# Value means read from tiles of two heads and all tokens, in pieces of 1536 bytes, outside the ring of query and key tiles

### What does this kernel compute?

```python
def _attn_ref(q, k, v):
    block, window = (32, 16)
    k_sum = k.reshape(B, H, nb, block, D).max(axis=3)
    v_sum = v.reshape(B, H, nb, block, D).mean(axis=3)
    ...
    scores_all = np.concatenate([scores_l_m, scores_s], axis=-1)
    ...
    v_all = np.concatenate([v, v_sum], axis=2)
    return np.matmul(a, v_all)

def _moe_ref(x, w_gate, w_val, w_out):      # x 1536x512, w_gate and w_val 512x1536
    g = x @ w_gate
    silu = g * (1.0 / (1.0 + np.exp(-g)))
    return silu * (x @ w_val) @ w_out

def _moe2_ref(x, w_in, w_out, a, b):        # w_in 512x2048, w_out 2048x512
    h = x @ w_in
    ...                                     # a rational function g of h, P(h) / Q(h)
    return g @ w_out
```

### What does the change do?

A tile for the means now holds 768 tokens of two heads: a partition takes 6 neighbouring tokens of a head, which is one piece of 6 x 64 x 4 = 1536 bytes where it was 512. There are 8 such tiles (4 to a batch) in place of 6, each with a semaphore and a place of its own in the last third of columns of `gv_raw`. The first four are loaded with no wait, behind the first q and k tiles. The ring carries only q and k tiles. `avg` has 6 slices of 24 columns in place of 3, and TensorE sums two heads at a time over 6 slices: 24 matmuls to a batch, as before. Three of the four tiles of batch 1 are used at g = 11 and the last at g = 12.

```diff
--- before.py
+++ after.py
@@ -68,6 +68,8 @@
     HP = KT
     assert 2 * D == P and KEYS <= P and NG % 2 == 0 and S % TQ == 0
     GT = TILE // TQ
+    RUN = S // P
+    assert S == RUN * P and RUN % 2 == 0 and 2 * HP == H and B * HP == 2 * KT
     assert NG % GT == 0
     assert FT1 % 2 == 0 and FT2 % 2 == 0 and FT2 - 2 - FT1 == 2
 
@@ -135,7 +137,7 @@
         ones = sb("ones", [P, TQ], BF16)
         logs = sb("logs", [P, NS], BF16)
         masks = sb("masks", [P, 3, KEYS], BF16)
-        avg = sb("avg", [P, NTILE, NS])
+        avg = sb("avg", [P, RUN, NS])
         bias = sb("bias", [P, 3, HP])
         total = sb("total", [P, 3, HP])
         inv = sb("inv", [P, 3, HP])
@@ -176,9 +178,12 @@
...
         W_PARTS = [(0, 2 * P), (2 * P, F1 // 2), (F1 // 2, F1)]
         W1O_PARTS = [(0, 2), (2, 4), (4, FT1)]
         assert all(lo % (2 * P) == 0 for lo, _ in W_PARTS)
+        last_part = slice(*W_PARTS[-1])
+        v_tile = [gv_raw[:, n, last_part].rearrange("p (h r d) -> p h r d", h=2, r=RUN) for n in range(B * HP)]
         ident_ready = sem("ident_ready")
         idle_ready = sem("idle_ready")
         win_ready = sem("win_ready")
@@ -187,6 +192,7 @@
         const_step = sem("const_step")
         nat_in = [sem(f"nat_in{i}") for i in range(NAT)]
         v_in = [sem(f"v_in{i}") for i in range(VS)]
+        v_tile_in = [sem(f"v_tile_in{n}") for n in range(B * HP)]
         qk_ready = sem("qk_ready")
         k_copied = sem("k_copied")
         k_odd_copied = sem("k_odd_copied")
@@ -264,10 +270,10 @@
         WEIGHTS_BEHIND = [14, 15, 21, 23]
 
         FIRST_TURNS = [("k", n) for n in range(NTILE)] + [("q", 0)]
-        START = FIRST_TURNS + [("v", n) for n in range(NTILE)]
+        START = FIRST_TURNS + [("v", j) for j in range(HP)]
 
         def halves(kind, n):
-            return [(kind, *divmod(n, NTILE), r) for r in range(2)]
+            return [(kind, *divmod(n, HP if kind == "v" else NTILE), r) for r in range(2)]
 
         def halves_at(g):
             if g < 0:
@@ -284,13 +290,13 @@
             if b + 1 < B:
                 found += [("k", b + 1, *divmod(m, 2)) for m, step in enumerate(K_STEPS) if step == i]
                 if i == NG - 1:
-                    found += [x for n in range(NTILE - 1) for x in halves("v", (b + 1) * NTILE + n)]
+                    found += [x for j in range(HP - 1) for x in halves("v", (b + 1) * HP + j)]
             if b > 0 and i == 0:
-                found += halves("v", (b + 1) * NTILE - 1)
+                found += halves("v", (b + 1) * HP - 1)
             return found
 
         order = [(g, half) for g in range(-1, N_G) for half in halves_at(g)]
-        tiles = [half[:3] for _, half in order if half[3] == 0]
+        tiles = [half[:3] for _, half in order if half[3] == 0 and half[0] != "v"]
         number = {tile: m for m, tile in enumerate(tiles)}
         last_use = {half[:3]: g for g, half in order}
         first_use = {half[:3]: g for g, half in reversed(order)}
@@ -301,8 +307,7 @@
 
         def nat_read(m):
 
-            kind, b, t = tile = tiles[m]
-            return (v_summed, NK * b + 2 * t + 2) if kind == "v" else (qk_ready, turned[(*tile, 1)] + 1)
+            return qk_ready, turned[(*tiles[m], 1)] + 1
 
         def by_parity(kind, b, t):
 
@@ -328,13 +333,18 @@
                 kind, b, t = tiles[m]
                 if m >= NAT:
                     sp.wait_ge(*nat_read(m - NAT))
-                rows = {"q": q, "k": k, "v": v}[kind][b, :, t * TILE:(t + 1) * TILE, :]
+                rows = {"q": q, "k": k}[kind][b, :, t * TILE:(t + 1) * TILE, :]
                 if by_parity(kind, b, t):
                     sp.dma_start(split_nat[m % NAT], rows.rearrange("h (p r) d -> p r h d", r=2)
                                  ).then_inc(nat_in[m % NAT], 16)
                 else:
                     sp.dma_start(nat[m % NAT].rearrange("p h r d -> p h (r d)"),
                                  rows.rearrange("h (p r) d -> p h (r d)", r=2)).then_inc(nat_in[m % NAT], 16)
+
+            def load_means(n):
+                b, t = divmod(n, HP)
+                sp.dma_start(v_tile[n].rearrange("p h r d -> p h (r d)"),
+                             v[b, 2 * t:2 * t + 2].rearrange("h (p r) d -> p h (r d)", r=RUN)).then_inc(v_tile_in[n], 16)
 
             def load_values(g):
                 b, i = divmod(g, NG)
@@ -370,12 +380,15 @@
 
                 return max(free, need - (4 if what == "tile" else 3)), need, what, n
 
-            loads = [by_need(-2 if m < NAT else last_use[tiles[m - NAT]], first_use[tiles[m]], "tile", m)
+            loads = [by_need(-2 if m < NAT else max(last_use[tiles[m - NAT]], -1), first_use[tiles[m]], "tile", m)
                      for m in range(len(tiles))]
+            loads += [(-2 if n < HP else NG - 6 + n % HP, 0 if n < HP else NG, "means", n) for n in range(B * HP)]
             loads += [by_need(max(g - VS + 1, -1), g + 1, "values", g) for g in range(N_G)]
             for _, _, what, n in sorted(loads, key=lambda load: (load[0], load[1], load[2] == "tile", load[3])):
                 if what == "tile":
                     load_tile(n)
+                elif what == "means":
+                    load_means(n)
                 else:
                     load_values(n)
                     if n in WEIGHTS_BEHIND:
@@ -432,7 +445,7 @@
                                         pattern=[[-1, TK]], channel_multiplier=1).then_inc(const_step, 1)
                 steps += 1
             nc.gpsimd.affine_select(out=avg[:], in_=avg[:], compare_op=ALU.is_ge, fill=0.0, base=0,
-                                    pattern=[[P, NTILE], [-BLOCK // 2, NS]], channel_multiplier=1).then_inc(const_step, 1)
+                                    pattern=[[1, RUN], [-BLOCK, NS]], channel_multiplier=RUN).then_inc(const_step, 1)
             steps += 1
             pool.wait_ge(const_step, steps)
             for i, off in enumerate((0, WINDOW, 2 * WINDOW)):
@@ -440,8 +453,8 @@
                 nc.gpsimd.affine_select(out=m, in_=m, compare_op=ALU.is_ge, fill=NEG, base=WINDOW - 1 - off,
                                         pattern=[[1, TK]], channel_multiplier=-1).then_inc(const_step, 1)
                 steps += 1
-            nc.gpsimd.affine_select(out=avg[:], in_=avg[:], compare_op=ALU.is_ge, fill=0.0, base=BLOCK // 2 - 1,
-                                    pattern=[[-P, NTILE], [BLOCK // 2, NS]], channel_multiplier=-1).then_inc(const_step, 1)
+            nc.gpsimd.affine_select(out=avg[:], in_=avg[:], compare_op=ALU.is_ge, fill=0.0, base=BLOCK - 1,
+                                    pattern=[[-1, RUN], [BLOCK, NS]], channel_multiplier=-RUN).then_inc(const_step, 1)
             nc.gpsimd.memset(masks[0:TQ, :, TK:KEYS], log_parts[0]).then_inc(const_step, 1)
             steps += 2
             for side in range(2):
@@ -591,7 +604,7 @@
 
             def copy_value_sums(g):
                 b = g // NG
-                act.wait_ge(v_summed, NK * (b + 1))
+                act.wait_ge(v_summed, 2 * HP * (b + 1))
                 if b:
                     act.wait_ge(o_ready, g - VS + 1)
                 for j in range(HP // 2, HP):
@@ -852,7 +865,7 @@
             def copy_value_sums(g):
 
                 b = g // NG
-                dve.wait_ge(v_summed, NK * (b + 1))
+                dve.wait_ge(v_summed, 2 * HP * (b + 1))
                 if b:
                     dve.wait_ge(o_ready, g - VS + 1)
                 for j in range(HP // 2):
@@ -1011,22 +1024,24 @@
 
             def use_half(half):
                 kind, b, t, r = half
-                m = number[kind, b, t]
-                slot = nat[m % NAT]
-                if r == 0:
-                    pe.wait_ge(nat_in[m % NAT], 16 * (m // NAT + 1))
                 if kind == "v":
                     n = bank_of[kind, b, 0, 0]
+                    if r == 0:
+                        pe.wait_ge(v_tile_in[b * HP + t], 16)
                 else:
                     n = bank_of[half]
+                    m = number[kind, b, t]
+                    slot = nat[m % NAT]
+                    if r == 0:
+                        pe.wait_ge(nat_in[m % NAT], 16 * (m // NAT + 1))
                 if half in bank_of and bank_before[n] is not None:
                     for signal in bank_copied(bank_before[n]):
                         pe.wait_ge(*signal)
                 if kind == "v":
 
-                    for j in range(HP):
-                        last = mm(vs_part(n, j), avg[:, t, :], slot[:, 2 * j:2 * j + 2, r, :], start=(t + r == 0),
-                                  stop=(t == NTILE - 1 and r == 1))
+                    for i in range(r * RUN // 2, (r + 1) * RUN // 2):
+                        last = mm(vs_part(n, t), avg[:, i, :], v_tile[b * HP + t][:, :, i, :], start=(i == 0),
+                                  stop=(i == RUN - 1))
                     last.then_inc(v_summed, 1)
                     return
                 for h in range(HP):
```

### What does the profiler show before the change?

How to read it: one execution, slowest core, us unless ns; L and a number is a source line. 1 busy time by engine, 2 the same in 40 slices (tenths; PEclk the granted TensorE clock), 3 DMA queues, 4 the chain that set the end, 5 groups by cost and what they waited for, 6 DMA issues and landing times.

```text
span 635.5 us, 10290 instructions
## 1 busy us (share of the span) xinstructions
PE 623.9 (98%) x3718; PEld 510.6 (80%) x3719; DVE 384.3 (60%) x597; ACT 355.3 (56%) x723; POOL 361.7 (57%) x304
## 2 busy tenths in 40 slices
PE   7889999999999999999999999999999999999998
PEld 4777788888888888888888887888888888888886
DVE  4788642222242222242222269999889898888886
ACT  5988732222232222232222378877887777887775
POOL 4657744444444444444444356777667776677763
PEclk9999999999999999999999999999999999999999
DMA  9999896000000000000000140000010000100001
GB/s 245 214 226 217 247 393 254 1 0 0 0 1 0 0 0 0 0 0 0 0 0 0 57 175 0 3 1 0 1 67 2 1 0 2 55 13 0 2 1 66
DMA packets 56180, 35.61 MB, mean 56 GB/s; under 512 B 38224, under 2 KB 48464, under 8 KB 55632
## 3 DMA queue, kind: packets, MB, share of 16 engines
q1 hardware_dynamic: 56144, 35.13, 19.4%
HBM read 31.98 MB, written 3.15 MB: 55 GB/s over the span
## 4 chain that ended last, share of the span: by engine, by line
PE 89%; DVE 5%; DMA 2%; POOL 2%; ACT 1%; issue 1%; DVEq 0%; ACTq 0%; POOLq 0%
PE psum L1129 17%; PE psum L1130 17%; PE psum L1131 17%; PE psum L1213 6%; PE psum L1214 6%; PE psum L1215 6%; PE psum L1103 5%; PE psum L1104 5%; PE psum L1105 5%; PE psum L1091 1%; DMA arena<-in_k 1%; PE psum L1073 1%; DMA arena<-in_q 1%; PE psum L1064 1%; PE psum L1038 1%
## 5 line engine op out<-in xcount | busy, mean ns | idle before, releaser
L1129 PE MATMUL psum<-xh,w_in 128*128 128x512 f32 (+1 forms) x480 | 187.3, 390 | 0.0
L1130 PE MATMUL psum<-xl,w_in 128*128 128x512 f32 (+1 forms) x480 | 186.8, 389 | 0.0
L1131 PE MATMUL psum<-xh,w_in 128*128 128x512 f32 (+1 forms) x480 | 186.8, 389 | 0.0
L479 POOL TENSOR_TENSOR w_o<-raw,w_o 128x512 fp32r<-128x512 f32 x84 | 108.6, 1293 | 117.1 <-ACT w_o L659 84.5
L881 DVE TENSOR_TENSOR arena<-psum,arena 128x512 f32<-128x512 f32 x36 | 24.9, 691 | 191.0 <-PE psum L1131 191.0
L479 POOL TENSOR_TENSOR w_in<-raw,w_in 128x1024 fp32r<-128x1024 f32 x35 | 83.9, 2397 | 72.9 <-ACT w_in L608 72.9
L1129 PEld LDWEIGHTS psum<-xh,w_in 128*128 128x128 f32 x480 | 90.1, 188 | 19.1 <-POOL w_in L479 0.5
L1131 PEld LDWEIGHTS psum<-xh,w_in 128*128 128x128 f32 x480 | 90.1, 188 | 18.7
L1130 PEld LDWEIGHTS psum<-xl,w_in 128*128 128x128 f32 x480 | 90.1, 188 | 18.5
L659 ACT CAST w_o<-raw 128x512 fp32r (+1 forms) x36 | 22.5, 624 | 126.9 <-PE psum L1105 125.6
L556 POOL TENSOR_TENSOR arena<-arena 128x512 f32<-128x512 f32 x48 | 62.3, 1298 | 43.9 <-ACT arena L738 43.9
(11 more groups left out here) (91 smaller groups left out, 1006.6 us busy)
## 6 DMA issues: line engine op xcount, KB each, us to landing
arena<-in_v SPq DMA_DIRECT2D x24, 192.0 KB, 5.7
arena<-in_moe_w_in SPq DMA_DIRECT2D x1, 4096.0 KB, 17.2
raw<-in_moe_w_out SPq DMA_DIRECT2D x1, 3072.0 KB, 12.2
out<-raw SPq DMA_DIRECT2D x12, 256.0 KB, 2.2
arena<-in_k SPq DMA_DIRECT2D x4, 512.0 KB, 5.8
raw<-in_moe_w_out SPq DMA_DIRECT2D x4, 512.0 KB, 8.6
raw<-in_moe_w_out SPq DMA_DIRECT2D x1, 2048.0 KB, 12.8
raw<-in_q SPq DMA_DIRECT2D x3, 512.0 KB, 6.2
```

The source lines that it names most:

```text
L479: nc.gpsimd.tensor_tensor(dst[LO], src, dst[HI].bitcast(F32), ALU.subtract).then_inc(lo_done, 1)
L1129: mm(bank, wh, xh[:, m, tok], start=(m == 0), stop=False)
L1130: mm(bank, wh, xl[:, m, tok], start=False, stop=False)
L1131: last = mm(bank, wl, xh[:, m, tok], start=False, stop=(m == KT - 1))
```

### How long did it take before?

| | before |
|---|---|
| median of 3 runs | 639.99 us (637.45 to 641.83) |
| profiled execution | 637.4 us, span 635.5 us |
| PE busy | 623.9 us (98%) |
| PEld / DVE / ACT / POOL busy | 510.6 / 384.3 / 355.3 / 361.7 us |
| granted TensorE clock | 0.999 of full speed |
| DMA, 0 to 110 us | 28.54 MB, mean 259 GB/s |
| loads of tiles for means | 6 x 512 KB |

### Faster or slower?

Slower: a run takes 0.59% more time than it did.

| | before | after |
|---|---|---|
| median | 640.38 us (637.45 to 643.18, 22 runs) | 643.39 us (641.56 to 647.77, 22 runs) |
| ratio to before | | 1.0059, 95% interval 1.0044 to 1.0075 |
| profiled execution | 637.4 us, span 635.5 us | 645.16 us, span 643.2 us |
| PE busy | 623.9 us | 630.7 us |
| DVE / ACT / POOL busy | 384.3 / 355.3 / 361.7 us | 384.1 / 355.1 / 362.2 us |

The changed kernel is slower by about 3 us. The matmul side of TensorE is busy 6.8 us longer with the same number of instructions (3718), and its weight loads 5.9 us longer (516.5 for 510.6); the other engines moved by 0.5 us at most.

A forecast was written before the change was run, and what follows sets the result against it. The two layers behind the attention keep TensorE busy without a gap, so only their earlier start could help. Load waits of 1.2 us plus 0.5 us of other idling made 1.7 us off 640.0: 638.3 us, range 635.0 to 641.5.

The forecast's parts named there:

- TensorE's work stays: 24 matmuls to a batch: Value means in the attention: TensorE still does 24 matmuls to a batch, so no added time was counted.
- 1.2 us of waits for loads would go: Attention, about 22 and 35 us: TensorE's waits for a q tile (0.7 us) and a key tile (0.5 us) go.
- 1.57 MB in larger pieces would take 1 to 2 us less ahead of the q tile: Loads ahead of the second q tile: 1 to 2 us less if larger pieces move faster than 202 to 268 GB/s.
- The way to the other side: Attention's start: batch 0's means delay the first q tile, all else starts 2 us later, 642 us; over 1% slower 0.03.

### Why was the prediction wrong?

The prediction was 638.3 us, 1.7 us less than before, and the changed kernel took 643.39 us beside 640.38, a ratio of 1.0059 (interval 1.0044 to 1.0075).

**The main cause is the order of the matmuls for the value means on TensorE.** Each writes only 24 partitions. Before, four in a row wrote the four quarters of the 128 partitions in turn, and the 24 matmuls of batch 0 (48 instructions) took 1.51 us; after, all of one head pair come in a row on one quarter, and they take 4.18 us, each instruction still 273 ns long. With only this order restored in the changed kernel, the time was 640.26 us beside 639.72 (ratio 1.0010, interval 0.9987 to 1.0032) and batch 0 took 1.51 us again. With only this order put into the kernel before, it was 644.22 us beside 639.72 (1.0065, interval 1.0044 to 1.0087) and batch 0 took 4.16 us. That the order did it is shown both ways. That the quarter of the partitions is what counts in it is argued: a head pair also has its own span of 128 columns in the bank of PSUM, the memory that TensorE writes, and no run moved the one without the other. Spans alone don't do it, as the four instructions that turn a q or k tile write four spans over all partitions and start 0.11 us apart.

The Trainium skill, page "TensorE: Matmul & The Clock Gate", section "Measured speedup vs the span model", has a speed-up of 2.38 for three matmuls packed side by side by columns of the array, with 32 output columns each and 512 streamed ones. The traces here, with 24 output columns and 128 streamed ones, agree in kind: four quarters in turn were 4.18 / 1.51 = 2.8 times as fast as one, and two in turn 4.18 / 2.40 = 1.7 times.

**The step that failed: "TensorE's work stays: 24 matmuls to a batch".** It put the cost of the new order at nothing. The count stayed, the time didn't. At full clock both batches took 1.51 + 1.72 = 3.23 us before and 4.18 + 3.28 + 1.49 = 8.95 us after, 5.7 us more. The diff shows it: the loop over head pairs, which stood inside the loop over slices of tokens, went outside, and the target `vs_part(n, j)` puts pair j at partition 32 j (and at column 128 j of the bank).

**Of the 5.7 us, 3.8 us reached the end.** This compares a second trace of the changed kernel, at full clock, with that of the kernel before. Batch 0's 2.67 us cost only 0.88 us by group 11. In the kernel before TensorE had stood still 0.68 us for the third q tile (the prediction called it the second) and 0.48 us for the third k tile of batch 1 (the prediction called it the first); now that it came later, it found both there. It also began the means 0.29 us earlier, and waits of 0.37 us for ScalarE and of 0.20 us with no cause named were gone, 2.0 us in all. Waits for GpSimd grew by 0.45 us, so these rows account for about 1.6 of the 1.8 us (2.67 - 0.88) that were made good. Batch 1's part had no such waits to hide in: 2.2 us for the first 18 matmuls and 0.8 us for the other 6 moved everything behind them (0.88 to 3.09 to 3.92 us), and the two layers started 3.8 us later. Over many runs the difference of the medians is 2.7 to 3.0 us.

**The step that 1.2 us of waits for loads would go came true in the trace, but not for the reason given.** They went because TensorE came later, and not because the tiles came sooner: the third q tile landed at 22.5 us before and 22.4 in the second trace of the changed kernel, and the third k tile of batch 1 at 35.7 and 36.7 us. With the order restored, TensorE waited 1.43 us for the last means tile of batch 0 and 0.85 us for the third k tile of batch 1, which landed at 36.6 us.

**The step that 1.57 MB in larger pieces would take 1 to 2 us less ahead of the q tile had its mechanism partly right, but the gain was spent at once.** With the order restored that tile landed at 22.3 us, 0.2 us sooner than before. The stretches 7 to 12, 12 to 17 and 17 to 22 us (busy us of PE, PEld, DVE, ACT, POOL, then clock, DMA share, GB/s) of the kernel before:

```profile
7.00:12.00 5.00, 4.91 (x35) 3.45 (x34) 3.81 (x4) 4.80 (x9) 1.40 (x3) 1.00 1.10 280
12.00:17.00 5.00, 3.75 (x98) 2.71 (x101) 3.17 (x5) 2.56 (x8) 0.69 (x3) 1.00 1.22 289
17.00:22.00 5.00, 3.93 (x80) 2.88 (x68) 3.19 (x9) 4.92 (x25) 3.07 (x5) 1.00 0.89 191
```

and of the changed kernel with the order restored:

```profile
7.00:12.00 5.00, 4.68 (x33) 3.19 (x32) 3.93 (x5) 4.81 (x9) 1.40 (x3) 1.00 1.13 304
12.00:17.00 5.00, 2.92 (x55) 1.69 (x54) 2.98 (x4) 2.55 (x10) 0.69 (x3) 1.00 0.99 264
17.00:22.00 5.00, 4.43 (x108) 3.66 (x108) 2.76 (x9) 3.60 (x18) 2.19 (x3) 1.00 0.82 177
```

The rate was higher by 24 GB/s in the first stretch and lower by 25 and 14 in the next two: 3.80 MB moved before (5 us x (280 + 289 + 191) GB/s) and 3.73 MB after. The window loads of values, 192 KB each in pieces of 256 bytes, kept the queue 3.43 us at the first of them before and 5.71 us there; the DMA engines were occupied for 0.82 to 1.22 of each of these stretches in both. That these window loads set the pace is the likely reading; it wasn't tried by itself. In the whole, the interval of this kernel reaches from 0.13% faster to 0.32% slower than before, with 1.0010 in the middle: the 1.7 us that the prediction expected (0.27%) are outside it, though this kernel waits for all four tiles at once, which the changed one doesn't.

**The way to the other side was named with the wrong cause.** The prediction priced a slower end at 642 us, from a first q tile delayed by the means, which lay outside its own range. The first scores started at 13.9 to 14.3 us in the two traces of the changed kernel and at 14.58 us before, so that tile wasn't late. The range ended at 641.5 us, too low for a cost of TensorE that wasn't looked for.

### What carries over to other kernels?

Matmuls with few output partitions were cheap here only as long as neighbours in program order wrote different quarters of the partitions; a change of data layout that turns the loops around can take this away with the count, the shapes and the time of one instruction unchanged. Before costing such work as "unchanged", divide a group's stretch in the timeline by its number of instructions, and compare that with the time of one. A tile cut by heads can still be used in turn over all heads, once all its tiles are there: here that took back the loss, within what 12 runs can tell.

### What did the runs show of the hardware?

Overlap came in steps: a stretch of 31 ns for each instruction with four quarters in turn, 50 ns with two, 87 ns with one, at a duration of 273 ns for each instruction.

The profiled executions of the changed kernel and of the one with the order restored both have a gap of TensorE near 50 us with no wait behind it, 1.67 and 2.43 us, in the middle of the four matmuls that place the masks, and the granted clock fell from 2.4 to 1.2 GHz soon after. Stretches of the second (busy us of PE, PEld, DVE, ACT, POOL, then clock, DMA share, GB/s):

```profile
52.00:53.00 1.00, 0.09 (x6) 0.09 (x8) 0.00 (x0) 0.00 (x0) 0.00 (x0) 1.00 0.56 115
...
54.00:55.00 1.00, 1.00 (x24) 0.82 (x24) 0.62 (x3) 0.35 (x2) 0.27 (x1) 0.50 0.81 183
```

The clock was at half for about 3.4 us in both, and the means of batch 1 began in it: with the order restored 36 instructions took 2.34 us, where before 32 in the same order took 1.07 us. In two other traces, of the order alone changed and of two pairs in turn, gaps of 1.06 and 1.20 us in the same group of matmuls left the clock at full speed.

The transfers of instructions to the core fit the gap in all six traces. The fifth of those of 16 KB on queue q8 (counted from the start of the span) ended at 50.6, 51.4, 52.6 and 50.3 us in the four traces with a gap (changed kernel, order restored, order alone changed, two pairs in turn), and TensorE went on 1.3 to 1.5 us behind it, at 52.1, 52.9, 54.1 and 51.6 us. In the two without a gap, the kernel before and the second trace of the changed one, it had ended at 45.3 and 46.2 us. So TensorE may have stood still for its own instructions. No run tried it, and why the transfer came late isn't known.

Executions with a mean clock of 0.997 or less were found for nearly every kernel, that before included (8 of 34, median 641.26 us beside 639.40 us for its others), 7 of 22 and then 0 of 10 for the changed kernel, and 6 of 12 with the order restored (642.47 beside 638.35 us). So the restored order may be 1 us faster than before where the clock holds. This split rests on few runs and shows nothing firm, and the cause of the gap stays open.
